# Closing a block of engine programs by semaphores alone, without GpSimd's drain

## The diff under test

`nc.Block` opens the region in which the engines' programs are built, and closes it where all engines meet.

```diff
-        block = ctx.enter_context(nc.Block())
+        block = ctx.enter_context(nc.Block(no_gpsimd_drain=True))
```

## The program it belongs to

```python
def _attn_ref(q, k, v, beta):
    B, H, S, D = q.shape                      # 4, 8, 768, 48
    k_n = k / (np.linalg.norm(k, axis=-1, keepdims=True) + 1e-06)
    state = np.zeros((B, H, D, D), dtype=np.float32)
    y = np.zeros_like(q)
    for t in range(S):
        kt, vt, bt = (k_n[:, :, t], v[:, :, t], beta[:, :, t, None])
        y[:, :, t] = np.einsum('bhd,bhde->bhe', q[:, :, t], state)
        v_old = np.einsum('bhde,bhd->bhe', state, kt)
        state = state + bt[:, :, :, None] * np.einsum('bhd,bhe->bhde', kt, vt - v_old)
    return y

def _moe_ref(x, w_in, w_out):                 # 3072 x 384, hidden 2048
    h = x @ w_in
    return (h * (1.0 / (1.0 + np.exp(-h)))) @ w_out

def _moe2_ref(x, w_skip, w_gate, w1, w2):     # 8 experts, hidden 1024
    do_compute = x @ w_skip > 0
    out = x.copy()
    xc = x[do_compute]
    logits = xc @ w_gate
    e_idx = np.argmax(logits, axis=1)
    probs = softmax(logits)                   # written out in the reference
    gate_w = probs[np.arange(len(xc)), e_idx]
    for e in range(E):
        mask = e_idx == e
        h = np.maximum(xc[mask] @ w1[e], 0.0)
        y[mask] = gate_w[mask, None] * (h @ w2[e])
    out[do_compute] = xc + y
    return out
```

## Where the time went without the edit

| what | value |
|---|---|
| time, median of 3 executions | 818.34 us (816.12 to 820.04) |
| time of the profiled execution | 819.51 us |
| span of the profiled execution | 817.7 us |
| PE busy | 777.4 us, 95% |
| DVE busy | 567.2 us, 69% |
| ACT busy | 360.1 us, 44% |
| POOL busy | 115.4 us, 14% |
| mean granted clock of TensorE | 0.99 |

### Its profile

How to read it: one execution, slowest core, us unless ns; L and a number is a source line. 1 busy time by engine, 2 the same in 40 slices (tenths; PEclk the granted TensorE clock), 3 DMA queues, 4 the chain that set the end, 5 groups by cost and what they waited for, 6 DMA issues and landing times.

```text
span 817.7 us, 28757 instructions
## 1 busy us (share of the span) xinstructions
PE 777.4 (95%) x12073; PEld 711.0 (87%) x12073; DVE 567.2 (69%) x1503; ACT 360.1 (44%) x1024; POOL 115.4 (14%) x287
## 2 busy tenths in 40 slices
PE   5978999999999999999999999999999999999993
PEld 3546888999899999899999999999999989999993
DVE  6889888868587786778777677654423577777751
ACT  2733533525335343443424535343443546556531
POOL 1000000001020010101002010000102153445542
PEclk9989999999999999999999999999999999999997
DMA  7672021222212223112230211211024447665600
GB/s 265 215 261 68 28 74 48 65 89 67 77 45 67 67 67 99 42 66 73 67 93 22 67 47 67 67 41 48 21 70 147 147 156 229 206 203 183 199 31 16
DMA packets 48094, 79.83 MB, mean 98 GB/s; under 512 B 5840, under 2 KB 35498, under 8 KB 47968
## 3 DMA queue, kind: packets, MB, share of 16 engines
q1 hardware_dynamic: 44544, 73.07, 27.6%
q0 software_dynamic: 3424, 4.93, 2.0%
HBM read 67.05 MB, written 13.19 MB: 98 GB/s over the span
## 4 chain that ended last, share of the span: by engine, by line
issue 72%; DMA 14%; POOL 8%; PE 3%; POOLq 1%; ACT 1%; SPq 0%
DMA id_table<-token,slot 6%; DMA out<-kv_t,ids_all 5%; POOL idle L697 3%; PE psum L1008 2%; POOL id_table L742 2%; POOL out L778 1%; POOL kq_t L752 1%; DMA early_x<-moe_w_in 1%; DMA early_x<-moe_w_out 1%; DMA id_table<-x_sb 1%; POOL kq_t L804 1%; PE psum L1009 1%; DMA ids_all<-id_table 0%; DMA kd<-kq 0%; POOLq L774 0%
## 5 line engine op out<-in xcount | busy, mean ns | idle before, releaser
L1035 PE MATMUL psum<-xt_hi,w_hi 128*128 128x256 f32 x768 | 225.1, 293 | 3.1 <-DVE xt_lo L1458 1.7
L1036 PE MATMUL psum<-xt_lo,w_hi 128*128 128x256 f32 x768 | 216.8, 282 | 0.0
L1037 PE MATMUL psum<-xt_hi,w_lo 128*128 128x256 f32 x768 | 216.7, 282 | 0.0
L1211 ACT ACTIVATE h_raw<-psum 128x256 f32<-128x256 f32 x192 | 73.7, 384 | 319.5 <-PE psum L1037 318.0
L1463 DVE TENSOR_TENSOR h_lo<-h_raw,h_hi 128x256 fp32r<-128x256 f32 x192 | 81.3, 423 | 155.3 <-ACT h_hi L1212 154.5
L1035 PEld LDWEIGHTS psum<-xt_hi,w_hi 128*128 128x128 f32 x768 | 144.5, 188 | 10.5 <-issue 2.2
L1037 PEld LDWEIGHTS psum<-xt_hi,w_lo 128*128 128x128 f32 x768 | 145.6, 190 | 0.0
L1036 PEld LDWEIGHTS psum<-xt_lo,w_hi 128*128 128x128 f32 x768 | 145.1, 189 | 0.0
L1059 PE MATMUL psum<-w_hi,h_hi 128*128 128x394 f32 x384 | 138.3, 360 | 0.8 <-DVE h_lo L1463 0.8
L1061 PE MATMUL psum<-w_hi,h_lo 128*128 128x394 f32 x384 | 131.1, 342 | 0.0
L1060 PE MATMUL psum<-w_lo,h_hi 128*128 128x394 f32 x384 | 131.0, 341 | 0.0
(11 more groups left out here) (188 smaller groups left out, 1097.2 us busy)
## 6 DMA issues: line engine op xcount, KB each, us to landing
kq_t<-kq SPq DMA_DIRECT2D x24, 512.0 KB, 3.3
bp<-moe_w SPq DMA_DIRECT2D x24, 512.0 KB, 4.4
kv_t<-kv SPq DMA_DIRECT2D x24, 384.0 KB, 3.2
bp<-moe_w SPq DMA_DIRECT2D x24, 384.0 KB, 4.1
kd<-kq SPq DMA_DIRECT2D x20, 256.0 KB, 3.3
x_table<-x_sb SPq DMA_DIRECT2D x13, 392.0 KB, 3.6
out<-x_sb SPq DMA_DIRECT2D x12, 384.0 KB, 3.7
dg<-moe_w SPq DMA_DIRECT2D x8, 384.0 KB, 3.8
```

The source lines that it names most:

```text
L1035: m(out, hi, x_hi, start=first, stop=False)
L1036: m(out, hi, x_lo, start=False, stop=False)
L1037: return m(out, lo, x_hi, start=False, stop=last)
L1211: a_.activation(h_raw[i % 2][:, :], up_ps[i % 2][:, 0:G2], ACT.Silu)
```

## On the chip

Faster: a run takes 0.72% less time than it did.

| | kernel before | with the change |
|---|---|---|
| time, median of 6 executions of each, side by side | 817.98 us (816.12 to 820.04) | 812.44 us (809.93 to 813.91) |
| time of the profiled execution | 819.51 us | 809.93 us |
| span of the profiled execution | 817.7 us | 808.0 us |
| last recorded instruction ends at | 811.63 us | 807.95 us |
| from there to the end of the span | 6.07 us | 0.05 us |

The ratio is 0.9928, with a 95% interval of 0.9907 to 0.9949; that is 5.9 us of 818 us, 4.2 to 7.6 us by the interval. The medians differ by 5.5 us and the means (818.02 and 812.13 us) by 5.9 us, both inside it. A second measurement gave 0.9926 (0.9909 to 0.9942). Each engine's list of instructions is the same in both kernels up to the end of the block, and the busy times agree: PE 777.4 us in both, GpSimd 114.2 us where it had 115.4.

The account below looks back on a forecast made before the run. The prediction took GpSimd's exposed drain in the silent 6.07 us as what the change removes, leaving the other 811.63 us untouched. It summed 818.3 - 3.9 = 814.4 us, with a range of 812.3 to 818.0 us.

Parts of the forecast that it names:

- Where the time lies: End of program: 6.07 us after the last recorded instruction with no engine at work, so GpSimd's work there is fully exposed.
- Which part of the change acts: Block end: GpSimd's drain is removed; the semaphore meeting is needed in some form before and after.
- How much of the 6.07 us is the drain: Block end: 0.3 to 1.0 us kept for the meeting, drain bounded at 5.1 to 5.8 us, estimated at 3.9 us.
- some three quarters of the bound, 3.9 us: Block end: estimated drain share of the 5.1 to 5.8 us bound, with nothing hidden under it.
- The quarter taken off: Block end: share of the bound left for fetched end-block code and closing instructions that both kernels have.
- the larger part of the chance (0.50): Whole kernel: chance of a time within 0.5%, beside 0.46 for faster and 0.04 for slower by over 0.5%.
- the low end: Whole kernel: 812.3 us, the whole bound of 5.8 us taken away, less the spread of the runs.
- the deduction for the meeting: Block end: 0.3 to 1.0 us of 6.07 us, read from GpSimd's and VectorE's waits at the start.
- The way to a slower time: Block end: drain nearly free, added drains and new meeting cost 1.0 us, giving 819.3 us; slower by over 0.5%: 0.04.
- That the transfers had landed: Block end: the 6.07 us can't be a transfer landing, since the program has already waited for all of them.

## Review

### Why the time fell by 5.9 us, and not by 3.9 us

The main cause: GpSimd's drain at the end of the block stood alone on the path that ends the program. A drain put at that place, with a mark behind it, lasted 5.95 us. Its length is 0.13 us plus 0.0815 us for each transfer that GpSimd has issued since its last drain, 71 in this program. The formula comes from small kernels that leave the computation out and drain behind 0 to 128 transfers, and four drains in the full kernel, behind 27, 44, 69 and 71 transfers, fit it within 0.04 us. Without the drain the median time is 812.44 us beside 817.98 us, ratio 0.9928 (0.9907 to 0.9949), which is 5.9 us by the ratio.

- **Where the time lies: right.** The forecast read 6.07 us between the last recorded instruction and the end of the span, with no engine busy and no byte moving, and held that whatever GpSimd does there is exposed in full. With the change the stretch is 0.05 us.
- **Which part of the change acts: right, and shown.** With the drain alone put back into the changed kernel, the stretch was 6.17 us again and the ratio to the kernel before 1.0004 (0.9986 to 1.0022). So the new form of the meeting and the plain drains of the other engines neither gain nor cost anything that can be measured, which here means more than 0.2%, or 1.8 us, of the time; by the stretches, 6.17 us beside 6.07, it is 0.1 us.
- **How much of the 6.07 us is the drain: this is the step that failed.** The forecast set aside 0.3 to 1.0 us for the meeting, and of the 5.1 to 5.8 us left gave the drain "some three quarters of the bound, 3.9 us", for possible code fetches and closing work. The term put at 3.9 us measures 5.95 us, 98% of the stretch and more than even the upper bound. In the changed kernel 0.05 us of the stretch are left for the meeting, fetched code and closing work together. The quarter taken off rested on no row. Hence 814.4 us where 812.44 us were measured, and the larger part of the chance (0.50) on a change within 0.5% where 0.72% came. That 812.44 us still lies inside the range of 812.3 to 818.0 us, by 0.14 us, is luck: the low end left 0.2 us for the spread of the runs (818.3 - 5.8 = 812.5), and the kernel before alone runs from 816.12 to 820.04 us.
- **Why the deduction for the meeting was wrong.** It was read at the program's start, where VectorE waited 1.0 us until it was let go. That time counts from the start of the span, and GpSimd still writes constants up to 0.63 us of it, so it isn't the price of a meeting. The 0.3 us that GpSimd sat behind its last constant are the nearer bound. At the end GpSimd comes last, and the stretch less the drain is smaller still: 6.07 - 5.92 = 0.15 us with the drain's length by the formula, an estimate. What no row of the kernel before could give is the drain's price by the transfer; it came from the small kernels.
- **The way to a slower time, a drain that is nearly free with the 6 us being code and closing work: it did not happen.** With two drains in a row at the end of the kernel before, the first took 5.95 us and the second, with the meeting, 0.29 us. Nearly free is only a drain with few transfers, or none, issued since the last one.
- **That the transfers had landed did not make the drain short.** The forecast held rightly that the stretch is no landing, and gave no reason for a long drain. In a small kernel without the computation, 8 transfers that had landed over 23 us earlier still cost 0.77 us in the drain, as much as the formula gives for fresh ones (0.78 us). It is paid by the transfer issued, not by the transfer under way. What the drain does for each of them is not shown.
- **The path, once more.** With an extra drain put ahead of the last wait and the block's own drain kept, the kernel took 812.19 us (ratio 0.992, 0.9889 to 0.9951). That drain lasted 5.78 us, of which 0.87 us delayed the last scatters, and the end was left with 0.43 us. So what cost 6 us was that a drain with so much to settle came where nothing else ran.

In the Trainium skill, "VectorE: DVE Perf Modes", section "The DRAIN you can't avoid", the drains that the runtime puts around a program are told as about 12 ns each on all five engines, and as boilerplate. No run here shows those. The drain that closes this program's block on GpSimd is another kind: one put in its place measured 5.95 us, so the page's 12 ns don't price it.

### What to carry to other kernels

Look at what lies between the last recorded instruction and the end of the span: that stretch is on the path by definition, and here it was nearly all one unrecorded instruction. If GpSimd issues transfers, count them in the groups and multiply: 71 x 0.0815 + 0.13 = 5.9 us for a drain behind them. If every transfer is already waited for by its semaphore, as here, the drain can be left out, or one put where GpSimd waits anyway; what else a drain may guard in another program, these runs don't show. To time an instruction that the trace doesn't list, write a small mark on each side of it.

### What the runs showed of the hardware that was not expected

- GpSimd's drain took 0.0815 us for each transfer issued since the last drain, up to 96 of them with 128 rows and up to 128 with 16 rows, whether plain or indirect, on one semaphore or (within 0.1 us) on eight, and also when they had landed over 23 us before; 0.13 us with none.
- Behind 113 transfers of 128 rows in a row without a drain, GpSimd stopped once for 3.32 us ahead of the next; the following drain then paid only for those issued after the stop, 47 of 160, in 3.96 us. With 128 transfers of 16 rows there was no such stop.
- The meeting of the five engines at the end of the program is short when the other four have already arrived. Without a drain the span ended 0.05 us behind GpSimd's last instruction. Behind a drain the rows leave 0.14 to 0.25 us beyond the drain's length by the formula: 6.07 - 5.92, 0.29 - 0.13, 0.43 - 0.29 and, with the new form of the meeting, 6.17 - 5.92 us.
- The spans of six executions of the changed kernel differ by up to 3.9 us. Between the two profiled executions, 3.7 us of the difference in span lay outside the changed end, 3.0 us of it before the first matmul of the dense layer at some 70 us; in a change of 6 us that is more than half of it.
